# Reordering the first half's attention and computing the upper gate columns in two column groups

**Profile.** One profiled execution on the slowest core, in us unless ns is written; L12 is line 12 of the kernel. 1 busy time (PEld: TensorE's weight loads), 2 busy tenths in 40 slices (PEclk: granted clock), 3 DMA queues, 4 the chain that ended last, 5 costly groups with the idle time before them and its releaser, 6 DMA issues.

```text
span 760.5 us, 17871 instructions
## 1 busy us (share of the span) xinstructions
PE 727.3 (96%) x6779; PEld 514.3 (68%) x6779; DVE 429.1 (56%) x930; ACT 392.3 (52%) x824; POOL 405.3 (53%) x403
## 2 busy tenths in 40 slices
PE   4799899999999999999999999998999999999996
PEld 3476566666666666766666666666788788788784
DVE  7788757776576676666775654646333333333331
ACT  3864577767767767757867764542122122222210
POOL 7654497878779779779787776252111111111111
PEclk9989999999999999999999999999999999999998
DMA  8928446555566563673762447983799766766773
GB/s 334 416 87 224 179 164 222 197 180 176 175 211 235 199 222 109 226 237 98 246 216 81 151 153 256 365 325 130 261 419 404 271 212 223 263 236 222 250 248 122
DMA packets 42695, 170.05 MB, mean 224 GB/s; under 512 B 5198, under 2 KB 13136, under 8 KB 37104
## 3 DMA queue, kind: packets, MB, share of 16 engines
q1 hardware_dynamic: 30160, 108.18, 40.7%
q10 hardware_dynamic: 8928, 50.51, 18.9%
q0 software_dynamic: 3520, 10.17, 3.5%
HBM read 132.30 MB, written 37.33 MB: 223 GB/s over the span
## 4 chain that ended last, share of the span: by engine, by line
PE 65%; POOL 11%; DVE 7%; issue 7%; DMA 4%; ACT 4%; SPq 0%; POOLq 0%; ACTq 0%; DVEq 0%
PE bank L1759 5%; PE bank L1761 5%; PE bank L1760 5%; PE bank L1750 5%; PE bank L1747 5%; PE bank L1748 5%; PE bank L1902 5%; PE bank L1904 5%; PE bank L1903 5%; PE bank L1868 4%; PE bank L1869 4%; PE bank L1870 4%; POOL act_buf L621 3%; POOL arena L615 3%; DMA arena<-rk_in_dram 2%
## 5 line engine op out<-in xcount | busy, mean ns | idle before, releaser
L621 POOL TENSOR_TENSOR act_buf<-act_buf 128x384 f16<-128x384 f32 x128 | 118.5, 925 | 120.8 <-ACT act_buf L835 120.1
L1326 DVE SCALAR_TENSOR_TENSOR act_buf<-neg,slope,bank 128x384 f32<-128x384 f32 x128 | 78.0, 610 | 107.6 <-ACT neg L828 107.3
L714 POOL DMA_INDIRECT out_dram<-neg,dest x28 | 27.6, 984 | 201.8 <-DVE neg L1576 201.8
L1759 PE MATMUL bank<-arena,act_buf 128*128 128x392 f16 x384 | 126.9, 330 | 0.1
L1760 PE MATMUL bank<-arena,act_buf 128*128 128x392 f16 x384 | 126.7, 330 | 0.0
L1761 PE MATMUL bank<-arena,act_buf 128*128 128x392 f16 x384 | 126.7, 330 | 0.0
L1747 PE MATMUL bank<-xh,arena 128*128 128x384 f16 x384 | 125.0, 326 | 1.4 <-DVE arena L1072 0.8
L1748 PE MATMUL bank<-xl,arena 128*128 128x384 f16 x384 | 124.9, 326 | 0.0
L828 ACT ACTIVATE neg<-bank 128x384 f32<-128x384 f32 x128 | 62.2, 486 | 104.8 <-PE bank L1750 103.9
L1868 PE MATMUL bank<-shared,arena 128*128 128x128 f16 x672 | 114.1, 219 | 1.9 <-DVE shared L1502 1.7
L1869 PE MATMUL bank<-shared,arena 128*128 128x128 f16 x672 | 114.1, 219 | 0.0
(11 more groups left out here) (189 smaller groups left out, 1555.0 us busy)
## 6 DMA issues: line engine op xcount, KB each, us to landing
arena<-expert_split ACTq DMA_DIRECT2D x28, 1536.0 KB, 7.7
arena<-w_exp_dram SPq DMA_DIRECT2D x32, 768.0 KB, 6.0
expert_split<-arena SPq DMA_DIRECT2D x32, 768.0 KB, 4.2
arena<-expert_split SPq DMA_DIRECT2D x9, 1536.0 KB, 9.9
arena<-rk_in_dram SPq DMA_DIRECT2D x24, 512.0 KB, 6.3
arena<-rk_tok_dram SPq DMA_DIRECT2D x24, 384.0 KB, 4.5
arena<-w_dram SPq DMA_DIRECT2D x24, 256.0 KB, 5.5
shared<-route_rows ACTq DMA_DIRECT2D x31, 197.0 KB, 2.5
```

The source lines that it names most:

```text
L621: pool.tensor_tensor(gl[:, f % 4, :], gf[:, f % 4, :], gh[:, f % 4, :], ALU.subtract).then_inc(gl_done, 1)
L1759: pe.matmul(at, gh[:, f % 4, ts], woh[:, f, :], start=(f == 0), stop=False)
```

**Old kernel.**

- median of 3 runs (lowest to highest): 762.64 us (762.43 to 763.9)
- the profiled execution: time, span: 762.61 us, 760.5 us
- granted TensorE clock, mean of the span: 0.992 of full speed
- TensorE (PE) busy: 727.3 us (96%)
- VectorE (DVE) / ScalarE (ACT) / GpSimd (POOL) busy: 429.1 / 392.3 / 405.3 us
- 0 to 10 us: PE busy: 2.35 us
- 10 to 20, 20 to 30, 30 to 40, 40 to 50 us: PE busy: 7.89, 6.77, 8.39, 9.46 us
- 50 to 60, 60 to 70, 70 to 80, 80 to 90 us: PE busy: 10.00, 9.75, 7.77, 9.76 us
- 90 to 100, 100 to 110, 110 to 120 us: PE busy: 10.00, 10.00, 9.21 us

**Computes.**

```python
# attention, for every batch and head, over 768 steps
cur = einsum('bhd,bhe->bhde', u * k_t, v_t)
y_t = einsum('bhd,bhde->bhe', r_t, state + cur)
state = w_t * state + einsum('bhd,bhe->bhde', k_t, v_t)
# 4 batches x 768 tokens, 8 heads x 48 = 384 channels
h = x @ w_in                                  # 384 -> 2048
g = maximum(h, 0) + alpha * minimum(h, 0)
x = g @ w_out                                 # 2048 -> 384
logits = x @ w_gate                           # 384 -> 8 experts
expert_idx = argmax(logits); gate_w = softmax(logits)[expert_idx]
out = gate_w * (maximum(x @ w1[e], 0) @ w2[e])   # for the tokens of expert e
```

**Patch.**

- TensorE's order in the first half's attention: chunk 1's `turn_k` ahead of chunk 2's `scores`; `attend` of chunk 1 goes into another bank and ahead of chunk 0's `turn_x`, which takes its waits on chunk 0's and chunk 1's `xt_evac` away. ScalarE's and VectorE's lists follow; on ScalarE `att_high` of chunk 1 and of chunk 2 goes ahead of other work, and the conversions of w_in and of w_out, 2.75 us each, go behind later pieces.
- The upper gate columns: in place of 24 fp32 matmuls with 128x128 weights and 8 moving columns, 6 matmuls with w_gate (padded to 32 columns) as weights and 512 moving columns, in two column groups of the array, then a ScalarE copy to SBUF and 4 matmuls that turn the result, beside the `turn_x` of chunk 0 of the second half.
- ScalarE's conversion of the upper w_out in the first half, one instruction at tile 7, becomes two, at tiles 7 and 9; the conversion of its gate columns moves from tile 5 to tile 6.
- VectorE's second `att_low` of the second half's chunks 0 and 1 moves one tile earlier.
- SyncE's loads of the expert weights wait for the gate matmuls instead of the finished columns.

```diff
--- before.py
+++ after.py
@@ -64,6 +64,7 @@
 H2OUT = 1.0 / (X2S * W1S * W2S)
 Y2OUT = 1.0 / (X1S * WIS * WOS)
 UP = 1
+GW = 32
 
 UPD = 16
 PART = 768
@@ -100,7 +101,7 @@
         u_rep = sb("u_rep", [128, DM], F32)
         alpha_sb = sb("alpha_sb", [128, NF], F32)
         slope = sb("slope", [128, NF], F32)
-        wg_sb = sb("wg_sb", [128, KD, NE], F32)
+        wg_sb = sb("wg_sb", [128, KD, GW], F32)
         pad_rows = sb("pad_rows", [128, ROWW], F32)
 
         sizes = [4 * CW, 8 * CW, 2 * NC * DM, NC * DM, NC * DM, 2 * NC * NP * (C + 1), 4 * CW, 8 * DM]
@@ -227,7 +228,7 @@
         w_count = lambda m: 16 * (m // 2 + 1 - (m % 2 == 0 and m > 2))
 
 
-        late_cols = xrow[:, 0, :, :].rearrange("p s n -> p (s n)")[:, 1024:1024 + 8 * NE]
+        late_cols = bank[6][:, 384:384 + 8 * NE]
         gcol = xrow[:, 0, :, :].rearrange("p s n -> p (s n)")
         wide = [wide_stage[:, 0, :], wide_stage[:, 1, :], act_buf[:, :], wide_more[:, :], w1_sb[0].bitcast(F32)]
         first_w_in = lambda i, part: part[:, :, i * (FF // 2):(i + 1) * (FF // 2)]
@@ -440,7 +441,7 @@
                 sp.dma_start(rows[REG * i:REG * i + 128, :], pad_rows[:, :]).then_inc(pads_out, 16)
             load_w(1, 0, 0)
             load_rk(1, 0, 0)
-            sp.wait_ge(gc_turned, 2)
+            sp.wait_ge(gc_ready, 3)
             sp.wait_ge(wide_free[0], 2)
             load_hu(0)
             load_hu(1)
@@ -796,14 +797,11 @@
                 act.activation(ex[:, :, :], ex[:, :, :], ACT.Exp).then_inc(ex_done, 1)
 
             def late_cols_copy():
-                act.wait_ge(gc_turned, 2)
-                act.activation(late_cols, b_gc[:, 0:8 * NE], ACT.Copy).then_inc(late_copied, 1)
+                act.wait_ge(gc_ready, 3)
+                act.activation(gcol[0:2 * GW, 0:512], b_gc[0:2 * GW, :], ACT.Copy).then_inc(late_copied, 1)
 
             def gate_cols_high(i, tile):
-                if i == 0:
-                    act.wait_ge(gc_turned, 1)
-                else:
-                    act.wait_ge(late_copied, 1)
+                act.wait_ge(gc_turned, i + 1)
                 act.activation(woh[:, 8 * i:8 * i + 8, DM:NW], tile.rearrange("p (f n) -> p f n", n=NE), ACT.Copy,
                                scale=WOS).then_inc(hi_done, 1)
 
@@ -820,6 +818,13 @@
             def w_out_high(i):
                 act.wait_ge(wide_in[3], 16 * (i + 1))
                 act.activation(woh[:, 8 * i:8 * i + 8, 0:DM], wide[3].rearrange("p (f n) -> p f n", n=DM),
+                               ACT.Copy, scale=WOS).then_inc(hi_done, 1)
+
+            def w_out_high_part(part):
+                act.wait_ge(wide_in[3], 32)
+                fs = slice(4 * part, 4 * part + 4)
+                act.activation(woh[:, 8 + 4 * part:12 + 4 * part, 0:DM],
+                               wide[3].rearrange("p (f n) -> p f n", n=DM)[:, fs, :],
                                ACT.Copy, scale=WOS).then_inc(hi_done, 1)
 
             def hidden_neg(g, f):
@@ -893,24 +898,24 @@
             att_high(0, 0, 0, 0, b_s)
             att_high(0, 0, 0, 1, b_y)
             turned_k(0, 0, 0, b_o[1])
-            v_high(0, 0, 1)
-            decayed_keys(0, 0, 2)
             att_high(0, 0, 1, 0, b_hid[0])
             att_high(0, 0, 1, 1, b_hid[1])
+            v_high(0, 0, 1)
             turned_k(0, 0, 1, b_o[1])
-            turned_x(0, 0, 0, b_o[2])
+            decayed_keys(0, 0, 2)
             decayed_state(0, 0, 1)
             v_high(0, 0, 2)
             gate_cols_copy(0)
-            w_in_high(0)
+            turned_x(0, 0, 0, b_o[2])
             att_high(0, 0, 2, 0, b_s)
             att_high(0, 0, 2, 1, b_y)
             turned_k(0, 0, 2, b_o[1])
-            turned_x(0, 0, 1, b_o[2])
+            turned_x(0, 0, 1, b_o[0])
             decayed_state(0, 0, 2)
-            w_out_high(0)
+            w_in_high(0)
             turned_x(0, 0, 2, b_o[2])
             gate_cols_copy(1)
+            w_out_high(0)
             gate_cols_high(0, b_gt[:, 0:8 * NE])
 
             def body(b, first, last):
@@ -951,7 +956,7 @@
                                 turned_x(nb, nh, c, b_y)
                                 if c + 1 < NC and update(nh, c + 1):
                                     decayed_state(nb, nh, c + 1)
-                            if start and f == 5:
+                            if start and f == 6:
                                 gate_cols_high(1, late_cols)
                             if f == 3:
                                 v_high(nb, nh, 1)
@@ -959,8 +964,8 @@
                                 decayed_keys(nb, nh, 2)
                             if f == 7:
                                 v_high(nb, nh, 2)
-                        if start and f == 7:
-                            w_out_high(1)
+                        if start and f in (7, 9):
+                            w_out_high_part(f // 9)
                         if f in highs:
                             unit_high(FIRST_UNIT[g] + highs.index(f))
                         if end and f == 3:
@@ -1113,7 +1118,7 @@
 
             def w_out_low(i, part):
                 fs = slice(8 * i + 4 * part, 8 * i + 4 * part + 4)
-                dve.wait_ge(hi_done, (2, 6)[i])
+                dve.wait_ge(hi_done, (2, 6 + part)[i])
                 dve.scalar_tensor_tensor(out=wol[:, fs, 0:DM],
                                          in0=wide[3].rearrange("p (f n) -> p f n", n=DM
                                                                        )[:, 4 * part:4 * part + 4, :],
@@ -1341,7 +1346,7 @@
                             mask(nb, nh, c, 0, b_s)
                             mask(nb, nh, c, 1, b_y)
                             att_low(nb, nh, c, 0, b_s)
-                            if start and c == 2:
+                            if start:
                                 att_low(nb, nh, c, 1, b_y)
                         if start and f == 3:
                             row_sums(nb, nh, 0)
@@ -1349,7 +1354,7 @@
                         if start and f == 7:
                             inverses(nb, nh, 2)
                         if f % 4 == 0 and f > 0:
-                            if not (start and c == 2):
+                            if not start:
                                 att_low(nb, nh, c, 1, b_y)
                             if update(nh, c):
                                 low_k(nb, nh, c, b_s)
@@ -1461,20 +1466,20 @@
             mask(0, 0, 1, 1, b_hid[1])
             row_sums(0, 0, 0)
             state(0, 0, 0, b_o[1])
-            y_rows(0, 0, 0, b_o[2])
             att_low(0, 0, 1, 0, b_hid[0])
             att_low(0, 0, 1, 1, b_hid[1])
             low_k(0, 0, 1, b_o[1])
-            low_x(0, 0, 0, b_o[2])
+            y_rows(0, 0, 0, b_o[2])
             mask(0, 0, 2, 0, b_s)
             mask(0, 0, 2, 1, b_y)
             row_sums(0, 0, 1)
-            y_rows(0, 0, 1, b_o[2])
+            y_rows(0, 0, 1, b_o[0])
             state(0, 0, 1, b_o[1])
+            low_x(0, 0, 0, b_o[2])
             att_low(0, 0, 2, 0, b_s)
             att_low(0, 0, 2, 1, b_y)
             low_k(0, 0, 2, b_o[1])
-            low_x(0, 0, 1, b_o[2])
+            low_x(0, 0, 1, b_o[0])
             row_sums(0, 0, 2)
             w_in_low(0, 0)
             y_rows(0, 0, 2, b_o[2])
@@ -1630,7 +1635,7 @@
                 if k == 0 and q > 0:
                     pe.wait_ge(gc_copied, q)
                 wt = wide[2].rearrange("p (k f) -> p k f", k=KD)
-                last = pe.matmul(b_gc[0:NE, :], wg_sb[:, k, :], wt[:, k, q * 512:(q + 1) * 512],
+                last = pe.matmul(b_gc[0:NE, :], wg_sb[:, k, 0:NE], wt[:, k, q * 512:(q + 1) * 512],
                                  start=(k == 0), stop=(k == KD - 1))
                 if k == KD - 1:
                     last.then_inc(gc_ready, 1)
@@ -1643,15 +1648,24 @@
                                         ident[0:NE, 0:NE])
                 last.then_inc(gc_turned, 1)
 
-            def late_gate_cols(tile):
+            def late_gate_cols():
 
                 pe.wait_ge(wide_in[1], 16)
                 wt = wide[1].rearrange("p (k f) -> p k f", k=KD)
-                for f in range(8):
-                    at = tile[:, NE * f:NE * (f + 1)]
-                    for k in range(KD):
-                        last = pe.matmul(at, wt[:, k, f * 128:(f + 1) * 128], wg_sb[:, k, :],
+                for k in range(KD):
+                    for q in range(2):
+                        last = pe.matmul(b_gc[GW * q:GW * (q + 1), :], wg_sb[:, k, :], wt[:, k, q * 512:(q + 1) * 512],
                                          start=(k == 0), stop=(k == KD - 1))
+                last.then_inc(gc_ready, 1)
+
+            def turn_late_cols():
+
+                pe.wait_ge(late_copied, 1)
+                chosen = ident[0:2 * GW, 0:2 * GW].rearrange("p (q n) -> p q n", q=2)[:, :, 0:NE]
+                by_half = late_cols.rearrange("p (q j n) -> p j q n", q=2, n=NE)
+                for j in range(4):
```

(21 more changed lines are left out.)

**Effect.** Faster: a run takes 0.58% less time than it did.

| | before | after |
|---|---|---|
| median, same chip and rounds (12 runs each) | 764.25 us | 760.24 us |
| ratio after to before, 95% interval | | 0.9942 (0.9926 to 0.9959) |
| the profiled execution: time, span | 762.61, 760.5 us | 760.99, 758.9 us |

The change makes the kernel 0.58% faster by the ratio, 4.4 us of 764.25 us (the two medians lie 4.0 us apart).

The account below looks back on a forecast made before the run. The prediction took TensorE to bound the kernel from about 37 us, working almost without a gap. Gains of 4, 1.5 and 0.5 us sum to 6 us, less 1 us absorbed: 5 us, giving 757.6 us, range 754.5 to 761.0 us.

Parts of the forecast that it names:

- The gate columns: Upper gate columns, holding TensorE 7.42 us: new form estimated at 4 us; with turn and clock counted as 4 us gain.
- the turn: Turning the upper gate columns' result on TensorE: estimated to cost 0.8 us.
- The clock: TensorE's granted clock, 0.66 over 50 to 60 us: should now stay up, giving some 1.5 to 2 us back.
- ScalarE's copy: Copy for the upper gate columns, late in ScalarE's list: said to cap the gain there.
- ScalarE's conversion of w_out: TensorE waits 2.26 us for the low k during one 2.75 us conversion; halving it was counted as 1.5 us gain.
- The first attention: First half's attention: TensorE's waits for the low x (1.19 us) go, w_in conversion comes later; counted 0.5 us gain.
- Absorption behind 100 us: Chain through GpSimd, expert loads and a load of w behind 100 us: 1 us of the gain allowed as absorbed.

**Why the prediction was right, and which of its terms were not.**

**The outcome.** The forecast was 5 us of gain and 757.6 us (754.5 to 761.0 us). Measured are a ratio of 0.9942, 4.4 us, and 760.24 us beside 764.25 us for the kernel before. Direction and size held; 1.6 us of the 2.6 us between 757.6 and 760.24 us are that the kernel before took 764.25 us there and not 762.64 us. The main cause is two parts of about equal weight, the gate columns and the two-part conversion of w_out (with VectorE's earlier low part of the attention weights), less a loss in the new orders of the first attention. Alone they measured 2.1 us, 3.2 us and minus 0.9 us (ratios 0.9972, 0.9958, 1.0012), which adds up to 4.4 us; with one part taken out of the whole change, the gate columns were worth 4.0 us and the conversion 4.1 us. Three additive effects fitted by least squares to the six ratios are about 2.4 us, 3.0 us and minus 1.6 us. Each ratio's interval is near plus or minus 0.2% (1.3 to 1.8 us), so which of the two is larger stays open, and so does whether each is worth more beside the other. That the sum came within 0.6 us of the gain is in part luck: against the four terms of the forecast, 4, 1.5, 0.5 and minus 1 us, stand 2.1, 3.2, minus 0.9 and 0 us, misses of up to 1.9 us each that cancel.

**The gate columns, counted 4 us.** The mechanism held: the 24 thin matmuls (7.42 us in the trace) became 2.77 us, because the two column groups do run side by side. The forecast had put them at 4 us and the turn at 0.8 us; they took 2.77 and 1.06 us. One group after the other would be, as an estimate, about 5.2 us (12 records at 0.43 us, the step from two to three records of the lower columns, 1.02 to 1.45 us). The Trainium skill, "TensorE: Matmul & The Clock Gate", section "Measured speedup vs the span model", gives a factor of 2.38 for three column tiles, which no run here has; with that estimate this trace gives 5.2 / 2.77 = 1.9 for two. The clock came back as forecast: in all four executions with the thin matmuls it stood at 0.50 at 56 to 58 us, in all four with the new form at 1.00, and from the k turn to hidden tile 5 it took 2.17 us in place of 3.37 us. The stretch to hidden tile 5 shrank by 5.0 us. What the sum lacked is a new wait: TensorE now comes to the attention's state before VectorE has the low fp16 part of the keys (the low k), and stands 1.76 us (1.16 us with the low part moved earlier, as in the changed kernel). The forecast had named ScalarE's copy as what caps the gain; it was VectorE's list, for ScalarE had its part of the keys done 2.2 us before VectorE began the low part. With the turn's 1.06 us this leaves, from the gate columns to the state near 80 us, 2.6 us alone (4.7 less 2.1 us), or 3.4 us beside the two other parts (4.8 less 1.4 us).

**ScalarE's conversion of w_out, counted 1.5 us.** TensorE's wait of 2.26 us for the low k near 80 us, behind one conversion of 2.75 us, fell to 0.75 us, or to 0.50 us in the changed kernel, which is the term as forecast. It was too small. Beside the gate columns the halved conversion and the earlier low part save 2.1 us in the trace (22.68 to 20.60 us), 1.5 us near 80 us and 0.6 us near 60 us, where the earlier low part alone shortens the wait for the low k. And in two of the four executions where TensorE had stood 1.99 us or more near 80 us, the granted clock fell to 0.50 right behind it, which took about 1.6 us more (36.3 and 36.5 us from there to a hidden tile near 115 us, in place of 34.7 to 34.9 us); in the four with a wait of 0.75 us or less it never fell. That this also makes up the rest of the 3.2 us in the timed runs was argued from these executions and not shown.

**The first attention, counted as 0.5 us of gain.** This step had the wrong sign. The prediction named the late conversion of w_in but weighed it against the missing waits of 1.19 us, and it overlooked VectorE's list, where the low part of w_in stands ahead of chunk 2's y rows, which TensorE turns for the first hidden tile. With the new orders alone that low part began at 34.79 us in place of 32.42 us, TensorE stood 1.88 us for the y rows, and from chunk 2's state to the first hidden tile it took 7.20 us in place of 5.27 us. The start of that tile, 39.06 us in place of 37.37 us, is a weaker sign, for it also differs between executions: with the gate columns alone, in the old order, it was 39.07 us. The kernel was 0.9 us slower with the orders alone (interval from 0.8 us faster to 2.8 us slower). The kernel with the gate columns and the conversion and without the orders was not run.

**Absorption behind 100 us, counted 1 us.** There is none: from the hidden tile near 115 us to the end all eight profiled kernels take 645.1 to 645.9 us. The load of w in the chain there moved with TensorE: it began at 107.54 us before and at 105.65 us in the changed kernel, 1.9 us sooner, as the state near 80 us did (80.24 and 78.31 us). The whole difference is made in the first 115 us.

**What to carry to other kernels.**

When a bounding engine gives work up, look at the next two waits behind it and at the list of the engine that ends them: here 2.1 us of 4.7 us went into an instruction order on VectorE that had fitted the slower stretch. A long instruction on a helper engine can be worth halving where short work of the critical chain queues behind it: the copy of k came 1.0 us sooner here. And before a helper's instruction is moved later, find what stands behind its consumer in the consumer's own list.

**What was unexpected of the hardware.**

TensorE's clock can fall while the engine is busy by the profile: with the 48 records of 128x8 fp32 matmuls PE was busy for all of 50 to 60 us, and the granted clock fell to 0.50 (1.2 GHz) from about 52 to 59 us. The same wait does not always bring the clock down: after 1.99 to 2.26 us of standing near 80 us it fell in two kernels and stayed whole in two, while after 1.88 us of standing ahead of the first hidden tile it fell in all four kernels that had that wait.

The start is not fixed either: the small load of u landed between 5 and 9 us in different executions, so TensorE's warm-up, which in five of the eight profiled executions began right as it landed, started anywhere from 5.7 to 8.9 us. In the 12 timed runs of the changed kernel the mean clock lay between 0.991 and 0.997, and the two fastest runs (757.57 and 757.79 us) had 0.996 and 0.997.
